# An attention and mixture-of-experts kernel on one core: VectorE's order of work in the first expert block, second batch keys loaded by head pairs, block means spread by GpSimd, third scores between the two halves of the means

### What is the reference?

```python
# attention: B, H, S, D = 2, 8, 768, 64; block 32, window 16
k_sum = k.reshape(B, H, nb, block, D).max(axis=3)
v_sum = v.reshape(B, H, nb, block, D).mean(axis=3)
scores_l = where(|i - j| < window, scale * q @ k.T, -1e9)
scores_s = scale * q @ k_sum.T + log(block)
a = softmax(concat(scores_l, scores_s)); x = a @ concat(v, v_sum)
# routing: every token goes to one of E = 8 experts, F = 1024
logits = x @ w_gate; e = argmax(logits); gate_w = softmax(logits)[e]
y = gate_w * (relu(x @ w1[e]) @ w2[e])
# last layer, d_ff = 2048
h = y @ w_in; out = maximum(0.01 * h, h) @ w_out
```

### Which lines change?

In the first block VectorE does `choose(1)` ahead of `split_w2(0, 0)`, and `later_experts()` ahead of `rest_of_relu(0, 5)`. TensorE's wait for the last attention output ahead of the first block is removed: only bank 2 is written there, and bank 4 is written after the last gate product. The last four operations on the first slots (`first_rests`) move from unit 17 to unit 16. The keys of the second batch are loaded by pairs of heads with a semaphore for each, and the strips of v of tile 1 are issued after the first pair. The block means of the first batch are computed in two halves with the scores of unit 2 between them, and GpSimd spreads them from `vw_first` instead of from a copy that ScalarE made in `vsum`.

```diff
@@ -183,7 +183,7 @@
...
         q_nat = att("q_nat", [P, QT, H, D])
-        vsum = att("vsum", [NSUM, B, H, D])
+        vsum = att("vsum", [NSUM, H, D])
         ksum_one = att("ksum_one", [P, B * PAIRS, NSUM])
@@ -276,7 +276,8 @@
...
         routing_consts = sem("routing_consts")
-        k_loaded = [[sem(f"k_loaded{b}{half}") for half in range(2)] for b in range(B)]
+        k_loaded = [sem(f"k_loaded{half}") for half in range(2)]
+        k_second_loaded = [[sem(f"k_second_loaded{half}{pr}") for pr in range(PAIRS)] for half in range(2)]
         vn_loaded = [sem(f"vn_loaded{half}") for half in range(2)]
@@ -396,10 +397,18 @@
...
 
-            def load_k(b, half, tiles=range(KJ)):
+            def load_k(half, tiles):
                 for j in tiles:
                     rows = slice((half * KJ + j) * P, (half * KJ + j + 1) * P)
-                    sp.dma_start(k_nat[b][:, half, j], k[b, :, rows, :].rearrange("h p d -> p h d")).then_inc(k_loaded[b][half], 16)
+                    sp.dma_start(k_nat[0][:, half, j], k[0, :, rows, :].rearrange("h p d -> p h d")).then_inc(k_loaded[half], 16)
+
+            def load_k_second(half, pairs):
+                for pr in pairs:
+                    heads = slice(2 * pr, 2 * pr + 2)
+                    for j in range(KJ):
+                        rows = slice((half * KJ + j) * P, (half * KJ + j + 1) * P)
+                        sp.dma_start(k_nat[1][:, half, j, heads],
+                                     k[1, heads, rows, :].rearrange("h p d -> p h d")).then_inc(k_second_loaded[half][pr], 16)
 
@@ -410,16 +419,17 @@
...
 
-            load_k(0, 0, [0, 2])
-            load_k(0, 1, [0])
+            load_k(0, [0, 2])
+            load_k(1, [0])
             load_q(0)
...
             load_q(2)
-            load_k(1, 0)
+            load_k_second(0, [0])
             load_strips(1)
+            load_k_second(0, range(1, PAIRS))
             sp.dma_start(w_gate[:], moe_w_gate.rearrange("(c p) e -> p c e", p=P)).then_inc(gate_loaded, 16)
@@ -430,7 +440,7 @@
...
                 if t == 2:
-                    load_k(1, 1)
+                    load_k_second(1, range(PAIRS))
 
@@ -573,9 +583,15 @@
...
                 b, i = divmod(t, QT)
-                pool.wait_ge(vsum_copied, b + 1)
+                if b == 0:
+                    pool.wait_ge(vsum_spread, 1)
+                    pool.wait_ge(vsum_ready, 2)
+                    means = vw[0][0:NSUM, 0, :, 0:D]
+                else:
+                    pool.wait_ge(vsum_copied, 1)
+                    means = vsum[:]
                 for s in (2 * i, 2 * i + 1):
-                    nc.gpsimd.tensor_copy(vw[b][0:NSUM, s, :, 0:D], vsum[:, b]).then_inc(vsum_ready, 1)
+                    nc.gpsimd.tensor_copy(vw[b][0:NSUM, s, :, 0:D], means).then_inc(vsum_ready, 1)
                     pool.wait_ge(vsum_ready, b * STRIPS + s + 1)
@@ -836,7 +852,7 @@
...
                 rows = slice((half * KJ + j) * P, (half * KJ + j + 1) * P)
-                act.dma_start(k_nat[0][:, half, j], k[0, :, rows, :].rearrange("h p d -> p h d")).then_inc(k_loaded[0][half], 16)
+                act.dma_start(k_nat[0][:, half, j], k[0, :, rows, :].rearrange("h p d -> p h d")).then_inc(k_loaded[half], 16)
 
@@ -932,11 +948,6 @@
...
                     exponentials(n + 1)
-                if n == 0:
-                    act.wait_ge(vsum_ready, 2)
-                    for i in range(4):
-                        last = nc.scalar.copy(vsum[:, 0, i * MG:(i + 1) * MG], vsum_ps[i])
-                    last.then_inc(vsum_copied, 1)
                 if g == 0 and t >= 1:
@@ -1171,10 +1182,10 @@
...
 
-            def copy_vsum(b):
-                dve.wait_ge(vsum_done, b + 1)
+            def copy_vsum():
+                dve.wait_ge(vsum_done, B)
                 for i in range(4):
-                    last = nc.vector.tensor_copy(vsum[:, b, i * MG:(i + 1) * MG], vsum_ps[i])
+                    last = nc.vector.tensor_copy(vsum[:, i * MG:(i + 1) * MG], vsum_ps[i])
                 last.then_inc(vsum_copied, 1)
@@ -1403,7 +1414,7 @@
...
                 if n == MEAN_STEP:
-                    copy_vsum(1)
+                    copy_vsum()
                 if n == ROUTE_STEP - 1:
@@ -1412,7 +1423,7 @@
...
                     first_slots()
-                if n == ROUTE_STEP + 3:
+                    dve.wait_ge(route_step, step[0])
                     first_rests()
@@ -1480,12 +1491,14 @@
...
                     later_tokens()
+                if f == 5:
+                    later_experts()
                 rest_of_relu(0, f, ROWS0)
                 if f == 1:
-                    split_w2(0, 0)
                     keep_logits(T - 1)
...
                     choose(1)
+                    split_w2(0, 0)
                 if f == 2:
@@ -1496,8 +1509,6 @@
...
                     hot_rows(T)
-                if f == 5:
-                    later_experts()
                 if f >= 5:
@@ -1591,7 +1602,7 @@
...
                 b, half, pr = piece(m)
-                pe.wait_ge(k_loaded[b][half], 16 * KJ)
+                pe.wait_ge(k_second_loaded[half][pr] if b else k_loaded[half], 16 * KJ)
                 if b:
@@ -1603,16 +1614,18 @@
...
 
-            def mean_first():
-                pe.wait_ge(avg_ready, 1)
-                pe.wait_ge(ksum_maxed, 2 * PAIRS)
-                pe.wait_ge(q_ready, 2)
-                for j in range(QT):
-                    pe.wait_ge(vn_loaded[j // (QT // 2)], 16)
+            def mean_first(half):
+                if half == 0:
+                    pe.wait_ge(avg_ready, 1)
+                    pe.wait_ge(ksum_maxed, 2 * PAIRS)
+                    pe.wait_ge(q_ready, 2)
+                pe.wait_ge(vn_loaded[half], 16)
+                for j in range(half * QT // 2, (half + 1) * QT // 2):
                     for i in range(4):
...
                                   start=(j == 0), stop=(j == QT - 1))
-                last.then_inc(vsum_done, 1)
+                if half == 1:
+                    last.then_inc(vsum_done, 1)
 
@@ -1630,11 +1643,12 @@
...
                 if t == 2:
-                    pe.wait_ge(vsum_copied, 1)
+                    pe.wait_ge(vsum_ready, 2)
+                    pe.wait_ge(vsum_spread, 1)
                 if t >= 2:
...
                 if 2 * t - 3 > MEAN_STEP:
-                    pe.wait_ge(vsum_copied, B)
+                    pe.wait_ge(vsum_copied, 1)
                 for pr in range(PAIRS):
@@ -1757,14 +1771,16 @@
...
             scores(1)
-            mean_first()
+            mean_first(0)
+            scores(2)
+            mean_first(1)
 
...
                     transpose_k(PIECES + n - K_STEP)
-                if n + 2 < UNITS:
+                if 0 < n < UNITS - 2:
                     scores(n + 2)
@@ -1779,9 +1795,7 @@
...
 
-            pe.wait_ge(x_ready, UNITS)
-            for bank in (2, 4):
-                mm(psum[:, bank, ROWS0:], ones[:], ones[:], start=True, stop=True)
+            mm(psum[:, 2, ROWS0:], ones[:], ones[:], start=True, stop=True)
 
@@ -1887,6 +1901,7 @@
...
             gate_logits(T - 1)
+            mm(psum[:, 4, ROWS0:], ones[:], ones[:], start=True, stop=True)
             hidden(0, 0, 2, ROWS0)
```

### What does the profiler show before the change?

One profiled execution on the slowest core, in us unless ns is written; L12 is line 12 of the kernel. 1 busy time (PEld: TensorE's weight loads), 2 busy tenths in 40 slices (PEclk: granted clock), 3 DMA queues, 4 the chain that ended last, 5 costly groups with the idle time before them and its releaser, 6 DMA issues.

```text
span 522.7 us, 9200 instructions
## 1 busy us (share of the span) xinstructions
PE 504.7 (97%) x3231; PEld 418.0 (80%) x3232; DVE 264.2 (51%) x530; ACT 240.2 (46%) x509; POOL 102.2 (20%) x174
## 2 busy tenths in 40 slices
PE   5899999899999999999999999999999999999996
PEld 5577777798888888888788888888888888888885
DVE  2778688474344340462264267446326735723731
ACT  4778678632444341443264256236335704633510
POOL 6144502734060201001400000240000014000011
PEclk9899999999999999999999999999999999999999
DMA  9999987506649631523236403250640524040001
GB/s 193 236 226 211 227 188 241 192 0 198 246 26 297 203 101 43 181 75 126 71 151 233 158 11 104 100 200 0 241 161 0 179 70 153 11 149 0 0 20 60
DMA packets 74145, 69.04 MB, mean 132 GB/s; under 512 B 47232, under 2 KB 49280, under 8 KB 74112
## 3 DMA queue, kind: packets, MB, share of 16 engines
q1 hardware_dynamic: 64128, 54.16, 36.2%
q0 software_dynamic: 3584, 10.50, 6.6%
q10 hardware_dynamic: 6400, 3.94, 2.7%
HBM read 58.62 MB, written 9.97 MB: 131 GB/s over the span
## 4 chain that ended last, share of the span: by engine, by line
PE 78%; DVE 1%; issue 0%; POOLq 0%; ACT 0%
PE psum L1871 12%; PE psum L1873 12%; PE psum L1872 12%; PE psum L1796 12%; PE psum L1798 12%; PE psum L1797 11%; PE psum L1735 2%; PE psum L1858 1%; PE psum L1849 1%; PE psum L1850 1%; PE psum L1859 1%; PE psum L1860 1%; PE psum L1851 1%; PE psum L1838 0%; DVE hot_row L1318 0%
## 5 line engine op out<-in xcount | busy, mean ns | idle before, releaser
L1796 PE MATMUL psum<-xT_hi,w_hi 128*128 128x512 f32 (+1 forms) x288 | 111.1, 386 | 0.5 <-issue 0.5
L1797 PE MATMUL psum<-xT_lo,w_hi 128*128 128x512 f32 (+1 forms) x288 | 110.3, 383 | 0.0
L1798 PE MATMUL psum<-xT_hi,w_lo 128*128 128x512 f32 (+1 forms) x288 | 110.3, 383 | 0.0
L1871 PE MATMUL psum<-w_hi,h_hi 128*128 128x512 f32 x280 | 109.9, 393 | 0.0
L1872 PE MATMUL psum<-w_lo,h_hi 128*128 128x512 f32 x280 | 109.0, 389 | 0.0
L1873 PE MATMUL psum<-w_hi,h_lo 128*128 128x512 f32 x280 | 109.0, 389 | 0.0
L1443 DVE TENSOR_TENSOR h_full<-psum,h_small 128x512 f32<-128x512 f32 x48 | 33.2, 691 | 75.1 <-ACT h_small L962 75.1
L962 ACT ACTIVATE h_small<-psum 128x512 f32<-128x512 f32 x48 | 28.7, 598 | 88.8 <-PE psum L1798 88.8
L1796 PEld LDWEIGHTS psum<-xT_hi,w_hi 128*128 128x128 f32 x288 | 54.1, 188 | 11.0 <-issue 0.9
L1798 PEld LDWEIGHTS psum<-xT_hi,w_lo 128*128 128x128 f32 x288 | 54.1, 188 | 10.1
L1797 PEld LDWEIGHTS psum<-xT_lo,w_hi 128*128 128x128 f32 x288 | 54.1, 188 | 9.9
(11 more groups left out here) (241 smaller groups left out, 593.3 us busy)
## 6 DMA issues: line engine op xcount, KB each, us to landing
w_raw<-in_moe_w_in SPq DMA_DIRECT2D x12, 1024.0 KB, 6.4
w_raw<-in_moe_w_out SPq DMA_DIRECT2D x6, 2048.0 KB, 8.3
w_raw<-in_moe_w SPq DMA_DIRECT2D x6, 1024.0 KB, 9.3
w_raw<-in_moe_w SPq DMA_DIRECT2D x3, 2048.0 KB, 9.6
x_rows_sb<-y_rows SPq DMA_DIRECT2D x12, 256.5 KB, 8.1
q_nat<-in_q SPq DMA_DIRECT2D x12, 256.0 KB, 6.6
x_rows<-x_cur ACTq DMA_DIRECT2D x12, 256.0 KB, 4.3
vw_first<-in_v SPq DMA_DIRECT2D x10, 192.0 KB, 5.1
```

The costliest lines, as they stand in the source:

```text
L1796: mm(h, w1_hi[:, c, cols], xT_hi[:, c, 0:n], start=(c == 0), stop=False)
L1797: mm(h, w1_hi[:, c, cols], xT_lo[:, c, 0:n], start=False, stop=False)
L1798: last = mm(h, w1_lo[:, c, cols], xT_hi[:, c, 0:n], start=False, stop=(c == KD - 1))
L1871: mm(y_ps[s % 2], h_hi[:, c, rows], w2_hi[:, c, :], start=(c == 0), stop=False)
```

### How long did it take before?

| | before |
|---|---|
| median of 3 runs | 527.6 us (526.15 to 529.01) |
| profiled execution: own time, span | 524.42 us, 522.7 us |
| PE busy | 504.7 us, 97% of the span |
| DVE, ACT, POOL busy | 264.2, 240.2, 102.2 us |
| granted TensorE clock, mean | 0.995 of full speed |
| chain that ended last | PE 78%, DVE 1% |

### Faster or slower?

About level: a run takes 0.48% more time than it did.

| | before | after |
|---|---|---|
| median | 526.19 us (524.18 to 529.53, 19 runs) | 528.77 us (526.53 to 532.08, 19 runs) |
| ratio of the two | | 1.0048, interval 1.0026 to 1.007 |
| profiled execution: own time, span | 524.42, 522.7 us | 528.2, 526.4 us |
| PE busy | 504.7 us | 508.0 us |
| granted TensorE clock, mean | 0.995 | 0.993 |

The change made the kernel slower by 2.6 us. The times of before are those taken together with the changed kernel.

The account below looks back on a forecast made before the run. TensorE was taken to bound the kernel; savings of 0.6 + 0.5 + 0.6 + 0.4 = 2.1 us off 527.6 us gave a forecast of 525.5 us, between 523.2 and 527.8.

Parts of the forecast that it names:

- What bounds the kernel: Whole kernel: TensorE, busy for 97% of the span, so only its idle time at a few waits can be gained.
- The key loads: Attention: a 0.6 us TensorE wait, taken to be for tile 1's strips of v, gives back 0.4 us by their earlier issue.
- the strongest way to a slower time: Attention: twelve small key loads delay queries and strips, TensorE waits some 2 us, means end later; about 528.5 us.
- Chosen experts ahead of the split of w2: First block: moving VectorE's 0.68 us split behind the choice cuts TensorE's 1.2 us wait by about 0.6 us.
- no wait for the last attention output: Ahead of the first block: the first hidden product doesn't need that output, so TensorE's 0.6 us wait goes whole.
- The plan ahead of the rest of row 5: First block: turning round VectorE's order cuts TensorE's 0.6 us wait for the plan by about 0.5 us.
- These three in the first block together: First block: chosen experts, last attention output and plan were to give 1.7 us in sum.
- First rests a wash: Attention: TensorE's 0.6 us wait for x_cur leaves unit 18, but a like wait arises in unit 17.
- Means and third scores zero: Attention: the new order only moves work; means end a little later, ScalarE's copy goes; counted as zero.

### Why was the prediction wrong?

The prediction was 525.5 us, 2.1 us faster than 527.6; the kernel became 2.6 us slower, 528.77 against 526.19 us, ratio 1.0048.

**The main cause is the loading of the second batch's keys in 24 pieces of 64 KB in place of 6 of 256 KB.** With the old key loads put back and all else of the change kept, the kernel took 523.54 us where the kernel before took 525.59 (ratio 0.9955). With the new key loads alone in the kernel before it took 530.08 us (ratio 1.0093). In both the strips of v of tile 1 move along with the keys; their new place was not tried alone, but the bytes ahead of the gate weights and of the queries of tiles 3 and 4 are the same in both orders.

**How it costs.** SyncE issues its loads in order, and a DMA issue holds it for some time. In the trace after, eleven of the twelve pieces of the second half took 0.47 us each, whether the DMA engines were full or partly idle, and the next issue began 0.04 us later. For the 768 KB (0.79 MB) of the second half of the keys:

| loads | SyncE held, us | moved meanwhile by the queue of SyncE's loads, MB | all queues, GB/s | kernel |
|---|---|---|---|---|
| 3 of 256 KB | 4.19 | 0.72 | 241 | before |
| 6 of 128 KB | 5.32 | 0.93 | 226 | pieces of 128 KB |
| 12 of 64 KB | 6.37 | 1.22 | 192 | after |
| 12 of 64 KB | 8.08 | 1.12 | 190 | new key loads alone |

The GB/s of the other three rows hold ScalarE's stores too (0.26 MB before), which fell outside this stretch in the kernel after, so they don't say how fast the loads went: by its own queue's bytes the kernel after moved 192 GB/s of loads and the kernel before 172 (an estimate, 0.72 MB by 4.19 us). What differs is the backlog, the bytes issued and not yet moved. Before, 0.79 MB were issued and 0.72 moved, so it stayed; after, 0.79 MB were issued and 1.22 moved, so it shrank by 0.43 MB.

The windows of the trace after for this stretch (busy time of PE, PEld, DVE, ACT, POOL; clock; DMA share; GB/s), and the DMA engines' busy tenths in 40 slices of it, after and then before:

```profile
29.15:35.50 6.35, 5.63 (x55) 4.62 (x55) 2.41 (x7) 2.50 (x7) 0.36 (x2) 0.73 1.08 192
```

```profile
DMA  9999999999999999999999999999976373469356
```

```profile
DMA  9998678999999999999999999999999999999999
```

After, the DMA engines finish what was queued and then stand partly idle while SyncE still issues small loads; before, they stay full to the end. A piece lands 2.6 us after its issue, a whole tile 5.7 us: the backlog that keeps the engines full is what the small loads lose. Everything behind them comes later, by 2.2 us for each half of the keys. The Trainium skill says the time that a sequencer takes to initiate a DMA "is usually small relative to the DMA itself" (DMA: Bandwidth & Descriptors, section Issuing engines are not separate DMA queues). For one piece this trace is near that, with 0.47 us of issue against 2.6 us to landing; for twelve in a row it isn't, since landings overlap and issues don't: toward their end the issues set the pace.

The times show what pieces of 64 KB cost; that it is by the number of issues is read from the traces and isn't borne out by every run. With pieces of 128 KB, half as many, SyncE was held for less (5.32 us), and yet the kernel took 529.58 us where the kernel before took 525.59 (ratio 1.0071), no better than with 64 KB. In its trace the queries of tile 4 still made TensorE wait for 2.5 us, and the first piece of w2 landed later than in the others (10.6 us after its issue against 9.0), with a wait of 3.2 us. Why half the issues gained nothing stays open.

**Why it reached the end.** The queries of tile 4 had almost no slack: before the change, issued at 30.91 us and landed 5.6 us later, at 36.51, for a reader at 36.89. Afterwards they were issued at 35.57 and landed in 5.4, and TensorE stood for 2.2 us. The gate weights and the queries of tile 3 cost 0.9 and 0.6 us more. Behind such waits the clock fell: groups that took 0.69 us took 1.14, in two stretches, at 31 and at 41 us. The first of them, from the transposition of tile 3's queries to unit 4's scores, took 3.59 us in place of 2.09 (30.46 to 32.55 before, 30.90 to 34.49 after), so about 1.5 us went to the clock there, and a like amount, 1.5 us, in the second (2.66 us before, 4.17 after). In all that is 3.7 us of waits and 3.0 us of clock. TensorE was 1.3 us ahead of the kernel before at the scores just ahead of these waits (27.69 against 28.97 us), and 5.6 us late behind them (45.17 against 39.55). These are the sums of one pair of executions. By the times of several, the new key loads cost 4.5 us where they were the only change. The Trainium skill has two levels for this clock, 1.2 and 2.4 GHz (TensorE: Matmul & The Clock Gate, section What's actually happening); the granted clock was 0.54 between 30.9 and 34.5 us, which is close to the lower one, so the trace agrees.

**It isn't the order of these loads.** With the small loads kept and the gate weights and queries issued ahead of them, the time was 529.11 us (ratio 1.0084), and the long wait, 2.9 us, stood at the strips of v of tile 3 instead, the first loads behind the run of small ones.

Now the steps of the prediction, one by one.

- *What bounds the kernel*: right. TensorE's idle time is what moved; only the clock, which is TensorE's too, was not thought of.
- *The key loads*: this is the step that failed. The strips of tile 1 were to come after a quarter of the keys and give back 0.4 us. That part came true, the wait of 0.6 us in unit 2 is gone. But the sum put nothing for what the splitting costs: twelve issues for the bytes of three hold SyncE for 2.2 us longer per half, and the queries behind them had 0.4 us to spare. That stood only as the strongest way to a slower time, with some 2 us of waits and 528.5 us, 0.9 us above the prediction's 527.6. The mechanism named there is the one that was found, but it was sized too low: the waits were 3.7 us, and the lower clock behind them, which wasn't thought of, added 3.0 us in the trace. That the measured 528.77 us stands so near to 528.5 is luck, since the kernel before measured 526.19 us beside it and not 527.6. Both facts could be read before: SyncE's timeline in this stretch has hardly a gap, and the landing of tile 4's queries stands beside its reader.
- *Chosen experts ahead of the split of w2, 0.6 us; no wait for the last attention output, 0.6 us*: the first is right in size. The second, a second step that missed, gave nothing. TensorE started the hidden rows earlier and then waited for the chosen experts just as long (1.1 us, and 1.2 before), since VectorE's choice follows a rounding that ScalarE makes only after the first piece of w2, and that load landed at 105.6 us (100.8 before), 7.6 us after the last product with v of attention in both. From that product to the count of the experts it was 11.30 us before and 10.64 after: 0.66 us in all, not 1.2.
- *The plan ahead of the rest of row 5, 0.5 us*: right; from the count to the second product 13.68 us became 13.24.
- *These three in the first block together*: 1.7 us forecast, 1.1 us found in the trace after, and 1.0 us in the trace of a kernel with this part alone, with the old loads and means, which took 523.89 against 524.99 us. That ratio, 0.999 (0.9968 to 1.0011), is by itself no proof of a gain.
- *First rests a wash*: right. The wait for x_cur that stood in unit 18, 0.6 us, is gone, and one of 0.5 us stands in unit 17, where x_cur now ends at 81.32 us, just ahead of its reader at 81.47.
- *Means and third scores zero*: near. TensorE's first transposition of p stands at 18.98 us after and at 19.19 before, and the first product with v at 20.65 and 20.86. With the old key loads put back, the rest of the change gained 2.05 us, which is more than the 1.1 us of the first block; where the rest comes from was not taken apart, and the intervals are wide enough to hold it.

The change without its key loads measured 2.05 us, near the forecast sum of 2.1 us, but that is luck. The 0.4 us for the strips aren't in that kernel, whose trace has the 0.6 us wait in unit 2 still, so the forecast for it was 1.7 us; and of these the 0.6 us for the last attention output gave nothing.

### What carries over to other kernels?

Splitting a load to have its first part sooner is paid by the loads behind it, when the issuing engine has no gaps: count the issues as well as the bytes, and multiply by the shortest issue of such a load in the trace (here 0.47 us, and 0.51 from one issue to the next). Before such a change, write down for each load behind it when it lands and when it is read; the smallest difference, here 0.4 us, is all that may be lost. Fewer and larger pieces aren't a sure way out: half as many pieces gained nothing here. And price a wait of two microseconds on TensorE higher than its length where the products behind it then run at the lower clock: here 2.2 us of wait cost 3.7 in the trace. Putting the loads that caused it back as whole tiles took the ratio from 1.0048 to 1.0021, 1.4 us, with an interval that reaches from nothing to about 3 us.

### What did the runs show of the hardware that was not expected?

- A load of 64 KB in rows of 256 bytes held SyncE for 0.47 us, and so did the gate weights' load of 16 KB. In the kernel after, eleven of twelve such loads in a row took exactly that, and the DMA engines were partly idle toward the end of the row; three of 256 KB kept them full and held SyncE for 4.19 us in place of 6.37.
- Single issues on SyncE were longer than the loads around them just behind a 256 KB store of ScalarE: 1.94 us for a 64 KB piece among pieces of 0.47 (new key loads alone), 1.50 us for the queries of tile 3 in the kernel after, where the kernel before took 0.51. It wasn't so each time, and the cause is not shown.
- A wait of 2.2 to 3.9 us had the lower clock behind it in four kernels, each time for some 3.5 to 5.8 us; so did one of 1.6 us in the kernel with the old key loads, and two waits close together, of 0.9 and 0.6 us, in the kernel after. In the kernel before, the waits that TensorE has between 20 and 48 us, none above 0.6 us, brought no fall there.
- The low clock near the start moved between executions: before, the two groups of means (the same products in both) took 1.49 us each, after, 0.85 us, and the granted clock between 16 and 28 us was 0.87 and 1.00. But the kernel with the old key loads, which has the new means as well, had 0.88 there, so the difference isn't the change's. A single pair of profiles can differ by a microsecond in this way.
